# A decayed-attention and gated-MLP kernel on one core: the first loads put in another order, and one product with w_k moved ahead of the last two weighings

## Chip, cores and metric

The kernel runs on one NeuronCore of a Trainium2 chip. The metric is the device time of one execution in microseconds (us), as the median over several executions. The engines are PE (TensorE, matmuls), DVE (VectorE), ACT (ScalarE), POOL (GpSimd) and SP (SyncE, which here only issues transfers).

## What is computed

Three layers follow one another. The shapes are batch B = 2, heads H = 8, sequence S = 768, head size D = 64, model size 512 and inner size 1024. Everything is float32.

```python
# 1. attention with decay, in blocks; a state is handed from block to block
intra = (q_b @ k_b.T) * Dmask          # Dmask[i, j] = lam ** (i - j) for i >= j
out_b = intra @ v_b + (q_b * lam_pow) @ kv_state
kv_state = lam ** block * kv_state + (k_b * rev_pow).T @ v_b
# 2. channel mixing on x = the heads side by side
xk = mu_k * x + (1 - mu_k) * x_prev    # x_prev: the token before
xr = mu_r * x + (1 - mu_r) * x_prev
y = sigmoid(xr @ w_r) * (relu(xk @ w_k) ** 2 @ w_v)
# 3. a five-tap causal convolution along the sequence as the gate
z = (sigmoid(conv5(y)) * (y @ w_val)) @ w_out
```

## The kernel before

**The attention.** The 1536 tokens are cut into 12 chunks of 128, six for each sequence, and the chunks are taken in six pairs p = 0 to 5. For a chunk n the work is:

- `scores(n)` on PE (k times q for 8 heads), then `weigh(n)` on DVE, which multiplies by the decay `dec` and writes pT.
- `decay_k(n)` on POOL writes kdec; `update(n)` on PE makes the addition to the state from it; `new_state(n)` on DVE adds it to `faded`, which `fade(n)` on ACT has made from the state before.
- `decay_q(n)` on POOL writes qd; `inter(n)` on PE is qd times the state of chunk n (the one that `new_state(n-1)` wrote), and `attend(n)` on PE adds pT times v in the same PSUM bank. `evacuate_x(p)` on ACT copies a pair's result into x.

**The layers behind it** run in three tiles t of 512 tokens. A product in full precision is three passes over a high and a low part of either factor (`three_pass`): high by high, low by high, high by low, with fp32r operands. So each operand is split first: the high part is a cast on ACT (`high`, `mix_high`, `kk_high`), and the low part a subtraction on DVE (`low`, `mix_low`, `kk_low`) or on POOL (its own `low`). `mix_part` on ACT and `mix` on DVE make xk and xr. `hidden(t, n)`, n = 0 to 7, is xk times a 128-column part of w_k: 12 matmuls. `receptance(t, m)` is the product with w_r, also 12 matmuls, and `value(t, m)` that with w_v, 24 matmuls. `relu` (ACT) and `square` (DVE) lie between `hidden` and `kk_high`, `kk_low`.

**What sets the order.** All of it is written by hand: each engine has one program, and semaphores join them. A wait on an engine holds back everything behind it. What matters here:

- SP issues all large loads in one queue: q and k of chunks 0 and 1, then k with v (`load_kv`) of chunks 0 and 1, then pair by pair, with w_k, w_r and w_v behind them. The small table `prm` (decay bases, mixing and filter coefficients) is loaded from ACT's queue.
- DVE waits for `prm`, makes `dec` by 8 scans, weighs chunk 0, makes `qdec` by 4 scans, then weighs chunk 1.
- POOL decays k of chunks 0 and 1 and then q of chunks 1 and 2. After the last pair it makes the low parts of pieces 1, 2, 3 of w_k, of both pieces of w_r and of all four of w_v, each 128x1024. DVE makes that of piece 0 of w_k.
- In the last pair PE runs `inter(10)`, `inter(11)`, `attend(10)`, `attend(11)` and then the eight `hidden(0, n)`.
- ACT runs `evacuate_x(5)`, which waits for `attend(11)`, then the high parts of w_k piece 3 and of w_r, then the four `mix_part` of xr, which the four `mix` of xr on DVE wait for. Behind those on DVE stand `square(0, 0)` and, in the end, the eight `kk_low` that `value(0, 0)` waits for.
- The last output chunk is made in two parts of 256 columns, so that the first is copied and stored while PE makes the second.

Of the kernel before, what the change touches and what calls it, by code (L numbers as in the profile page):

```python
# [33 lines left out]
OUT_CH = NT * CT  # L34

# [14 lines left out]
def build(nc, prm_in, qk_in, kv_in, w_k, w_v, w_r, w_val, w_out, out):  # L50
    with ExitStack() as ctx:
# [79 lines left out]
        prm_here = sem("prm_here")  # L131
# [16 lines left out]
        wk_lo_first = sem("wk_lo_first")  # L148
# [57 lines left out]
        def _(sp):  # L206
# [46 lines left out]

            for n in range(OUT_CH):
                if n < OUT_CH - 1:
                    sp.wait_ge(out_ready, n + 1)
                    sp.dma_start(out[n * CH:(n + 1) * CH, :], out_sb[n // CT][:, n % CT, :]).then_inc(stored, 16)
                else:
                    for half in range(2):
                        cols = slice(half * DM // 2, (half + 1) * DM // 2)  # L260
                        sp.wait_ge(out_ready, n + 1 + half)
                        sp.dma_start(out[n * CH:(n + 1) * CH, cols], out_sb[n // CT][:, n % CT, cols]).then_inc(stored, 16)
# [3 lines left out]
        def _(pool):  # L266
# [33 lines left out]
            decay_k(1)  # L300
            pool.wait_ge(qdec_ok, PAIRS)
            decay_q(1)
            decay_q(2)
# [8 lines left out]
            for i in range(1, 4):  # L312
                low(wk, wk_raw, i, wk_hi, wk_lo)
# [6 lines left out]
        def _(act):  # L320
# [81 lines left out]
            def evacuate(t, c):  # L402
                n = CT * t + c
                if n < OUT_CH - 1:
                    act.wait_ge(proj_done, n + 1)
                    nc.scalar.copy(out_sb[t][:, c, :], ps[:, bank_of("proj", t, c), :]).then_inc(out_ready, 1)
                else:
                    for half in range(2):
                        cols = slice(half * DM // 2, (half + 1) * DM // 2)
                        act.wait_ge(proj_done, n + 1 + half)  # L410
                        nc.scalar.copy(out_sb[t][:, c, cols],  # L411
                                       ps[:, (bank_of("proj", t, c) + half) % 8, 0:DM // 2]).then_inc(out_ready, 1)

            act.dma_start(prm[:, :], prm_in).then_inc(prm_here, 16)
# [16 lines left out]
            evacuate_x(3)  # L431
            fade(9)
# [3 lines left out]
            for i in range(3):  # L436
# [61 lines left out]
        def _(dve):  # L498
# [95 lines left out]
            dve.wait_ge(dec_ok, H)  # L594
            weigh(0)
            dve.wait_ge(zero_ok, 1)
# [16 lines left out]
            for p in range(2, NP):  # L613
# [16 lines left out]
                if p == 5:  # L630
                    low(wk, wk_raw, 0, wk_hi, wk_lo_first)
# [59 lines left out]
        def _(pe):  # L691
            def three_pass(to, pairs):
                last = len(pairs) - 1
                for i, (left, right) in enumerate(pairs):
                    nc.tensor.matmul(to, left(0), right(0), start=(i == 0), stop=False)  # L695
# [19 lines left out]
            def update(n):  # L715
# [4 lines left out]
                i = n % IN_BUFS  # L720
                pe.wait_ge(kv_here[i], 16 * (n // IN_BUFS + 1))
# [33 lines left out]
            def attend(n):  # L755
                b, c = at(n)
                i = n % IN_BUFS
                pe.wait_ge(kv_here[i], 16 * (n // IN_BUFS + 1))
# [14 lines left out]
            def hidden(t, n):  # L773
# [31 lines left out]
            def value(t, m):  # L805
                if m == 0:
                    pe.wait_ge(kk_lo, FT * (t + 1))
                    pe.wait_ge(wv_lo, 4)
# [3 lines left out]
                            for f in range(FT)]).then_inc(v_done, 1)  # L812
# [16 lines left out]
            def project(t, c):  # L829
# [12 lines left out]
                if CT * t + c == OUT_CH - 1:  # L842
                    halves = [(bank, 0, DM // 2), ((bank + 1) % 8, DM // 2, DM)]
# [15 lines left out]
            update(1)  # L859
            inter(1)  # L860
            attend(1)
            scores(3)
# [9 lines left out]
            for p in range(2, NP):  # L872
# [4 lines left out]
                inter(2 * p + 1)  # L877
                attend(2 * p)
# [4 lines left out]
            for t in range(NT):  # L883
                for n in range(FT):
# [70 lines left out]
```

## Time and profile before

| what | us |
|---|---|
| median of 3 runs (277.58 to 279.51) | 277.77 |
| the profiled execution | 278.59 |
| its span, from the first to the last recorded work | 276.5 |
| what lies around the span | 2.09 |
| PE busy | 268.1 |
| DVE busy | 167.3 |
| ACT busy | 125.3 |
| POOL busy | 48.7 |

The busy time of an engine is an average over stages with different limits. In the first 45 us, the attention, the load queue is full, and all engines work on one another's results. Behind that PE has matmuls of 512 columns to do without a break.

### The profile page before, as it was taken

The numbers are of one execution on the slowest core, as the hardware profiler recorded it, in microseconds if no ns is written. First come the engines' busy times: TensorE is split into PE (matmuls) and PEld (weight loads), VectorE is DVE, ScalarE is ACT, GpSimd is POOL, SyncE is SP. The second block draws the span as 40 slices with busy tenths as digits, with TensorE's granted clock in tenths as the row PEclk, the third lists the DMA queues.
The fourth block names the chain that finished last, engine by engine and source line by source line (L and its number), as shares of the span: only waits on it lengthen the run. The fifth ranks groups of instructions, "written<-read, shape, count | busy, mean of one in ns | idle before, by whom it ended". The sixth has DMA issues, their size and how long they took to land.

```text
span 276.5 us, 4258 instructions
## 1 busy us (share of the span) xinstructions
PE 268.1 (97%) x1740; PEld 225.0 (81%) x1740; DVE 167.3 (60%) x248; ACT 125.3 (45%) x223; POOL 48.7 (18%) x35
## 2 busy tenths in 40 slices
PE   8599988999999999999999999999999999999996
PEld 7589977888888888888888888888888888888885
DVE  4956981899979113455886535337978599425000
ACT  2137668769477213457821143749217305412121
POOL 1677757916900000000000000000000000000000
PEclk9999999999999999999999999999999999999999
DMA  7999995000000000000000000350000000310323
GB/s 253 414 405 409 406 406 229 0 0 2 0 0 0 2 0 0 0 0 2 0 0 0 5 0 0 117 188 0 0 0 2 0 0 0 116 38 0 114 78 114
DMA packets 7506, 22.83 MB, mean 83 GB/s; under 512 B 960, under 2 KB 1216, under 8 KB 7488
## 3 DMA queue, kind: packets, MB, share of 16 engines
q1 hardware_dynamic: 7344, 22.55, 21.1%
q8 instruction: 14, 0.23, 0.3%
q10 hardware_dynamic: 144, 0.02, 0.0%
q14 instruction: 4, 0.03, 0.0%
HBM read 19.42 MB, written 3.15 MB: 82 GB/s over the span
## 4 chain that ended last, share of the span: by engine, by line
PE 94%; DVE 2%; issue 1%; ACT 0%
PE ps L696 28%; PE ps L695 28%; PE ps L697 28%; PE ps L763 4%; PE ps L711 3%; PE ps L750 2%; PE ps L728 1%; DVE qdec L598 1%; DVE pT L505 0%; DVE state L522 0%; ACT out_sb L411 0%; DVE state L519 0%; DVE om L600 0%
## 5 line engine op out<-in xcount | busy, mean ns | idle before, releaser
L695 PE MATMUL ps<-xk_h,wk_h 128*128 128x512 f32 x96 | 37.5, 390 | 0.0
L697 PE MATMUL ps<-xk_h,wk_l 128*128 128x512 f32 x96 | 37.4, 389 | 0.0
L695 PE MATMUL ps<-kk_h,wv_h 128*128 128x512 f32 x96 | 37.3, 389 | 0.0
L696 PE MATMUL ps<-kk_l,wv_h 128*128 128x512 f32 x96 | 37.3, 389 | 0.0
L697 PE MATMUL ps<-kk_h,wv_l 128*128 128x512 f32 x96 | 37.3, 389 | 0.0
L696 PE MATMUL ps<-xk_l,wk_h 128*128 128x512 f32 x96 | 37.3, 389 | 0.0
L568 DVE SCALAR_TENSOR_TENSOR gate<-x,prm,gate 128x512 f32<-128x512 f32 x48 | 32.6, 744 | 0.0
L544 DVE SCALAR_TENSOR_TENSOR kk_f<-ps,ring 128x512 f32<-128x512 f32 x24 | 16.5, 688 | 23.8 <-ACT ring L364 23.8
L381 ACT ACTIVATE gate<-x,prm 128x512 f32<-128x512 f32 x12 | 8.6, 724 | 38.9 <-DVE x L554 38.9
L364 ACT ACTIVATE ring<-ps 128x512 f32<-128x512 f32 x24 | 14.3, 596 | 26.0 <-PE ps L697 26.0
L549 DVE TENSOR_TENSOR kk_l<-kk_f,kk_h 128x512 fp32r<-128x512 f32 x24 | 21.2, 883 | 1.8 <-ACT kk_h L368 1.8
L695 PEld LDWEIGHTS ps<-xk_h,wk_h 128*128 128x128 f32 x96 | 18.0, 188 | 3.9 <-issue 0.2
L695 PEld LDWEIGHTS ps<-kk_h,wv_h 128*128 128x128 f32 x96 | 18.0, 188 | 3.8
L696 PEld LDWEIGHTS ps<-kk_l,wv_h 128*128 128x128 f32 x96 | 18.0, 188 | 3.8
L696 PEld LDWEIGHTS ps<-xk_l,wk_h 128*128 128x128 f32 x96 | 18.0, 188 | 3.7
L697 PEld LDWEIGHTS ps<-xk_h,wk_l 128*128 128x128 f32 x96 | 18.0, 188 | 3.7
L697 PEld LDWEIGHTS ps<-kk_h,wv_l 128*128 128x128 f32 x96 | 18.0, 188 | 3.7
L696 PE MATMUL ps<-w_l,gh 128*128 128x512 f32 (+1 forms) x52 | 19.4, 373 | 0.0
L697 PE MATMUL ps<-w_h,gl 128*128 128x512 f32 (+1 forms) x52 | 19.4, 373 | 0.0
L695 PE MATMUL ps<-w_h,gh 128*128 128x512 f32 (+1 forms) x52 | 19.4, 373 | 0.0
L695 PE MATMUL ps<-xr_h,wr_h 128*128 128x512 f32 x48 | 18.7, 389 | 0.0
L696 PE MATMUL ps<-xr_l,wr_h 128*128 128x512 f32 x48 | 18.7, 389 | 0.0
(72 smaller groups left out, 498.0 us busy)
## 6 DMA issues: line engine op xcount, KB each, us to landing
qk<-in_qk SPq DMA_DIRECT2D x12, 512.0 KB, 11.2
kv<-in_kv SPq DMA_DIRECT2D x10, 512.0 KB, 12.0
out<-out_sb SPq DMA_DIRECT2D x11, 256.0 KB, 2.0
wk_raw<-in_w_k SPq DMA_DIRECT2D x4, 512.0 KB, 12.8
wv_raw<-in_w_v SPq DMA_DIRECT2D x4, 512.0 KB, 11.0
wr_raw<-in_w_r SPq DMA_DIRECT2D x2, 512.0 KB, 14.9
w_raw<-in_w_val SPq DMA_DIRECT2D x2, 512.0 KB, 4.4
w_raw<-in_w_out SPq DMA_DIRECT2D x2, 512.0 KB, 6.8
```

Source lines behind the costliest of these rows:

```text
L364: nc.scalar.activation(ring[:, n % 4, :], ps[:, bank_of("mlp", t, n), :], ACT.Relu).then_inc(relu_ready, 1)
L381: nc.scalar.activation(like(t, gate[t][:, k, :]), x_cols(t, k, HALO), ACT.Copy, scale=prm[:, col:col + 1]).then_inc(tap0, 1)
L544: nc.vector.scalar_tensor_tensor(out=kk_f[:, n, :], in0=ps[:, bank_of("mlp", t, n), :], scalar=0.0, in1=ring[:, n % 4, :], op0=ALU.max, op ...
L549: nc.vector.tensor_tensor(kk[1][:, n, :], kk_f[:, n, :], f32(kk[0][:, n, :]), ALU.subtract).then_inc(kk_lo, 1)
L568: nc.vector.scalar_tensor_tensor(out=like(t, gate[t][:, k, :]), in0=x_cols(t, k, HALO - j), scalar=prm[:, col:col + 1], in1=like(t, gate[t ...
L598: nc.vector.tensor_tensor_scan(qdec[:, a, :], prm[:, LAM_B + a:LAM_B + a + 1].to_broadcast([P, CH]), zeros[:, :], 1.0, ALU.mult, ALU.add). ...
L695: nc.tensor.matmul(to, left(0), right(0), start=(i == 0), stop=False)
L696: nc.tensor.matmul(to, left(0), right(1), start=False, stop=False)
L697: done = nc.tensor.matmul(to, left(1), right(0), start=False, stop=(i == last))
L711: last = nc.tensor.matmul(ps_s[n % 2][row][:, cols], qk[i][rows_of(row), 1, cols], qk[i][rows_of(row), 0, cols], start=True, stop=True)
L750: last = nc.tensor.matmul(place_of(n, row, a), state[rows_of(row), n % 4, a * D:(a + 1) * D], qd[rows_of(row), n % 4, a * P:(a + 1) * P], ...
L763: last = nc.tensor.matmul(place_of(n, row, a), kv[i][:, 1, h * D:(h + 1) * D], pT[:, n % 4, row, a * P:(a + 1) * P], start=(opens(n, False ...
```

## The change

It does six things:

- `prm` is loaded first in SP's queue, and no longer from ACT's.
- v of chunk 0 is a transfer of its own, ahead of k of chunk 0, with its own semaphore; q and k of chunk 2 come ahead of k and v of chunk 1, those of chunk 3 ahead of k and v of chunk 2.
- On POOL `decay_q(1)` goes ahead of `decay_k(1)`; on PE `update(1)` goes behind `attend(1)`. On DVE the wait for the zeros, which the four scans for `qdec` need, stands ahead of `weigh(0)`; the scans stay behind it.
- `hidden(0, 0)` moves into the last pair, between `inter(11)` and `attend(10)`. What it needs moves with it: ACT makes the high part of w_k's piece 0 right behind `evacuate_x(3)`, and POOL makes the low part of piece 0 right behind its last `decay_q`. DVE makes those of pieces 1 and 2 in exchange.
- The first `value` waits for the pieces of w_v one by one.
- The last output chunk is cut at column 384 in place of 256.

```diff
+            sp.dma_start(prm[:, :], prm_in).then_inc(prm_here, 16)
             load_qk(0)
             load_qk(1)
-            load_kv(0)
+            sp.dma_start(kv[0][:, 1:, :], kv_in[0, :, 1:, :]).then_inc(v0_here, 16)
+            sp.dma_start(kv[0][:, 0:1, :], kv_in[0, :, 0:1, :]).then_inc(kv_here[0], 16)
+            load_qk(2)
             load_kv(1)
-            for p in range(1, NP - 1):
+            load_qk(3)
+            load_kv(2)
+            load_kv(3)
+            for p in range(2, NP - 1):
...
             decay_k(0)
-            decay_k(1)
             pool.wait_ge(qdec_ok, PAIRS)
             decay_q(1)
+            decay_k(1)
...
-            for i in range(1, 4):
+            for i in (0, 3):
                 low(wk, wk_raw, i, wk_hi, wk_lo)
...
-            act.dma_start(prm[:, :], prm_in).then_inc(prm_here, 16)
...
             evacuate_x(3)
+            high(wk, wk_raw, 0, wk_here, wk_hi)
             fade(9)
             mix_high(0, 3, 0)
             fade(10)
             evacuate_x(4)
-            for i in range(3):
+            for i in range(1, 3):
                 high(wk, wk_raw, i, wk_here, wk_hi)
...
+            dve.wait_ge(zero_ok, 1)
             weigh(0)
-            dve.wait_ge(zero_ok, 1)
...
                 if p == 5:
-                    low(wk, wk_raw, 0, wk_hi, wk_lo_first)
+                    low(wk, wk_raw, 1, wk_hi, wk_lo_mid)
+                    low(wk, wk_raw, 2, wk_hi, wk_lo_mid)
...
-                if t == 0 and n == 0:
-                    pe.wait_ge(wk_lo_first, 1)
-                elif t == 0 and n % 2 == 0:
-                    pe.wait_ge(wk_lo, n // 2)
+                if t == 0 and n in (0, 6):
+                    pe.wait_ge(wk_lo, n // 6 + 1)
+                if t == 0 and n in (2, 4):
+                    pe.wait_ge(wk_lo_mid, n // 2)
...
                 if m == 0:
                     pe.wait_ge(kk_lo, FT * (t + 1))
-                    pe.wait_ge(wv_lo, 4)
+
+                def piece_of_wv(f):
+                    if t == 0 and m == 0 and f % 2 == 0:
+                        pe.wait_ge(wv_lo, f // 2 + 1)
...
             scores(2)
-            update(1)
             inter(1)
             attend(1)
+            update(1)
             scores(3)
...
                 inter(2 * p)
                 inter(2 * p + 1)
+                if p + 1 == NP:
+                    hidden(0, 0)
                 attend(2 * p)
                 attend(2 * p + 1)
...
-                for n in range(FT):
+                for n in range(1 if t == 0 else 0, FT):
                     hidden(t, n)
```

The last chunk's parts go by `CUTS = (0, 384, DM)` on PE, ACT and SP alike.

On PE, around the last pair, before (ps is PSUM, kv_104 and kv_105 hold chunks 10 and 11; L750 is `inter`, L763 `attend`, L728 `update`, L695 to L697 the three passes):

```order
39 L728 MATMUL ps<-kv_104,kdec 64x64 x8
40 L750 MATMUL ps<-qd,state 64x128 x16
41 L763 MATMUL ps<-pT,kv_104 64x128 x8
42 L763 MATMUL ps<-pT,kv_105 64x128 x8
43 L695 MATMUL ps<-xk_h,wk_h 128x512
```

The same place on PE now (L762 is `inter`, L778 `attend`, L705 to L707 the three passes):

```order
39 L740 MATMUL ps<-kv_104,kdec 64x64 x8
40 L762 MATMUL ps<-qd,state 64x128 x16
41 L705 MATMUL ps<-xk_h,wk_h 128x512
42 L706 MATMUL ps<-xk_l,wk_h 128x512
43 L707 MATMUL ps<-xk_h,wk_l 128x512
44 L705 MATMUL ps<-xk_h,wk_h 128x512
...
52 L707 MATMUL ps<-xk_h,wk_l 128x512
53 L778 MATMUL ps<-pT,kv_104 64x128 x8
54 L778 MATMUL ps<-pT,kv_105 64x128 x8
```

Twelve matmuls of 512 columns now stand between the last `inter` and the last two `attend`, and nothing else moved there.

On ACT, from the evacuation of pair 3 to the mixing for xr, before (x<-ps is `evacuate_x`, faded `fade`, xk_h `mix_high`, wk_h and wr_h `high`):

```order
14 L327 COPY x<-ps 128x4x256
15 L335 ACTIVATE faded<-state,qdec 128x64 x4
16 L358 CAST xk_h<-xk_f 128x512
17 L335 ACTIVATE faded<-state,qdec 128x64 x4
18 L327 COPY x<-ps 128x4x256
19 L341 CAST wk_h<-wk_raw 128x1024 x3
20 L327 COPY x<-ps 128x4x256
21 L341 CAST wk_h<-wk_raw 128x1024
22 L341 CAST wr_h<-wr_raw 128x1024 x2
23 L352 ACTIVATE xr_f<-x,prm 128x512 x4
```

And on ACT now:

```order
13 L334 COPY x<-ps 128x4x256
14 L348 CAST wk_h<-wk_raw 128x1024
15 L342 ACTIVATE faded<-state,qdec 128x64 x4
16 L365 CAST xk_h<-xk_f 128x512
17 L342 ACTIVATE faded<-state,qdec 128x64 x4
18 L334 COPY x<-ps 128x4x256
19 L348 CAST wk_h<-wk_raw 128x1024 x2
20 L334 COPY x<-ps 128x4x256
21 L348 CAST wk_h<-wk_raw 128x1024
22 L348 CAST wr_h<-wr_raw 128x1024 x2
23 L359 ACTIVATE xr_f<-x,prm 128x512 x4
```

One of the three casts of w_k has moved up, ahead of `fade(9)`. The chain from `evacuate_x(5)` (row 20 of either) to the mixing for xr is as before.

## Rows read from the trace of the kernel before

**Rows 1.** Windows: busy us (and instructions) of each engine, granted clock, DMA share, GB/s
```profile
45.20:273.90 228.70, 228.70 (x1020) 189.81 (x1020) 135.30 (x188) 102.83 (x172) 22.39 (x9) 1.00 0.07 23
```
**Rows 2.** PE's timeline, 0 to 46 us: start, duration, line, operation, count, idle before
```profile
4.59 2.06 PE L711 MATMUL ps<-qk 64*128 64x128 f32 x32
8.41 1.09 PE L763 MATMUL ps<-pT,kv 128*64 128x128 f32 x16 [1.77 <-DVE pT L505]
...
10.40 1.16 PE L711 MATMUL ps<-qk 64*128 64x128 f32 x16 [0.43 <-DMA qk<-in_qk]
...
13.04 0.67 PE L750 MATMUL ps<-qd,state 64*64 64x128 f32 x16 [0.86 <-DVE state L519]
...
42.00 1.75 PE L763 MATMUL ps<-pT,kv 128*64 128x128 f32 x26
44.56 0.60 PE L763 MATMUL ps<-pT,kv 128*64 128x128 f32 x6 [0.80 <-issue]
45.08 0.50 PE L695 MATMUL ps<-xk_h,wk_h 128*128 128x512 f32 x1
```
**Rows 3.** DVE's timeline, 4 to 66 us
```profile
4.31 2.63 DVE L592 TENSOR_TENSOR_SCAN dec<-prm,ident 128x128 f32<-128x128 f32 x8 [3.11 <-DMA prm<-in_prm]
...
8.18 2.94 DVE L598 TENSOR_TENSOR_SCAN qdec<-prm,zeros 128x128 f32<-128x128 f32 x4
...
38.43 1.55 DVE L535 TENSOR_TENSOR xk_l<-xk_f,xk_h 128x512 fp32r<-128x512 f32 x2
40.84 0.42 DVE L522 TENSOR_TENSOR state<-faded,ps 128x256 f32<-128x256 f32 x1 [0.85 <-PE ps L728]
...
49.70 7.69 DVE L529 SCALAR_TENSOR_TENSOR xr_f<-x,om,xr_f 128x512 f32<-128x512 f32 x4 [6.11 <-ACT xr_f L352]
57.31 0.68 DVE L544 SCALAR_TENSOR_TENSOR kk_f<-ps,ring 128x512 f32<-128x512 f32 x1
57.91 0.68 DVE L535 TENSOR_TENSOR xr_l<-xr_f,xr_h 128x512 fp32r<-128x512 f32 x1
...
65.72 2.30 DVE L549 TENSOR_TENSOR kk_l<-kk_f,kk_h 128x512 fp32r<-128x512 f32 x1
```
**Rows 4.** POOL's timeline, 34 to 65 us
```profile
34.97 1.39 POOL L273 TENSOR_TENSOR kdec<-kv,dec 128x512 f32<-128x512 f32 x1 [1.28 <-DMA kv<-in_kv]
36.33 2.50 POOL L285 TENSOR_TENSOR qd<-qk,qdec 128x512 f32<-128x512 f32 x2
43.36 7.20 POOL L292 TENSOR_TENSOR wk_l<-wk_raw,wk_h 128x1024 fp32r<-128x1024 f32 x3 [4.52 <-ACT wk_h L341]
50.51 5.67 POOL L292 TENSOR_TENSOR wr_l<-wr_raw,wr_h 128x1024 fp32r<-128x1024 f32 x2
64.49 11.41 POOL L292 TENSOR_TENSOR wv_l<-wv_raw,wv_h 128x1024 fp32r<-128x1024 f32 x4 [8.31 <-ACT wv_h L341]
```
**Rows 5.** ACT's timeline behind the last pair
```profile
45.19 1.02 ACT L327 COPY x<-ps 128x1024 f32<-128x1024 f32 x1 [0.96 <-PE ps L763]
46.10 1.05 ACT L341 CAST wk_h<-wk_raw 128x1024 fp32r<-128x1024 f32 x1
```
**Rows 6.** All engines' timeline around the first product with w_v
```profile
76.38 0.68 DVE L549 TENSOR_TENSOR kk_l<-kk_f,kk_h 128x512 fp32r<-128x512 f32 x1
...
77.87 0.39 PE L695 MATMUL ps<-kk_h,wv_h 128*128 128x512 f32 x1
```
**Rows 7.** The end: matmuls of 256 columns, the last copy, and transfers with us to landing
```profile
273.50 0.28 PE L695 MATMUL ps<-w_h,gh 128*128 128x256 f32 x1
...
273.62 0.28 PE L696 MATMUL ps<-w_l,gh 128*128 128x256 f32 x1
...
274.06 0.37 ACT L411 COPY out_sb<-ps 128x256 f32<-128x256 f32 x1 [1.06 <-PE ps L697]
```
**Rows 8.** Transfers issued from 260 us on: count, KB each, us from issue to landing
```profile
out<-out_sb SPq DMA_DIRECT2D x5, 256.0 KB, 2.0
out<-out_sb SPq DMA_DIRECT2D x2, 128.0 KB, 1.7
```

More of the change, by code:

```diff
@@ L34 @@
 OUT_CH = NT * CT
+CUTS = (0, 384, DM)
 LAM_A, LAM_B, MU, CONV = 0, H, H + PAIRS, H + PAIRS + 2 * KT
@@ L128, in build @@
         f32 = lambda z: z.bitcast(F32)
-        prm_here = sem("prm_here")
+        prm_here, v0_here = sem("prm_here"), sem("v0_here")
         qk_here = [sem(f"qk_here{i}") for i in range(IN_BUFS)]
@@ L147, in build @@
             sem(z) for z in "wk_hi wk_lo wr_hi wr_lo wv_hi wv_lo w2_hi w2_lo".split()]
-        wk_lo_first = sem("wk_lo_first")
+        wk_lo_mid = sem("wk_lo_mid")
         (xk_part, xk_full, xk_hi, xk_lo, xr_part, xr_full, xr_hi, xr_lo) = [
@@ L259, in _ @@
                     for half in range(2):
-                        cols = slice(half * DM // 2, (half + 1) * DM // 2)
+                        cols = slice(CUTS[half], CUTS[half + 1])
                         sp.wait_ge(out_ready, n + 1 + half)
@@ L408, in evacuate @@
                     for half in range(2):
-                        cols = slice(half * DM // 2, (half + 1) * DM // 2)
+                        cols = slice(CUTS[half], CUTS[half + 1])
                         act.wait_ge(proj_done, n + 1 + half)
                         nc.scalar.copy(out_sb[t][:, c, cols],
-                                       ps[:, (bank_of("proj", t, c) + half) % 8, 0:DM // 2]).then_inc(out_ready, 1)
-            act.dma_start(prm[:, :], prm_in).then_inc(prm_here, 16)
+                                       ps[:, (bank_of("proj", t, c) + half) % 8, 0:CUTS[half + 1] - CUTS[half]]).then_inc(out_ready, 1)
             act.wait_ge(warm_ok, 1)
@@ L691, in _, with three_pass @@
         def _(pe):
-            def three_pass(to, pairs):
+            def three_pass(to, pairs, ahead=None):
                 last = len(pairs) - 1
                 for i, (left, right) in enumerate(pairs):
+                    if ahead:
+                        ahead(i)
                     nc.tensor.matmul(to, left(0), right(0), start=(i == 0), stop=False)
@@ L720, in update @@
                 i = n % IN_BUFS
+                if n == 0:
+                    pe.wait_ge(v0_here, 16)
                 pe.wait_ge(kv_here[i], 16 * (n // IN_BUFS + 1))
@@ L757, in attend @@
                 i = n % IN_BUFS
-                pe.wait_ge(kv_here[i], 16 * (n // IN_BUFS + 1))
+                if n == 0:
+                    pe.wait_ge(v0_here, 16)
+                else:
+                    pe.wait_ge(kv_here[i], 16 * (n // IN_BUFS + 1))
                 pe.wait_ge(p_ready, 2 * n + 2)
@@ L811, in value @@
                            [(lambda z, f=f: wv[z][:, f * DM + m * P:f * DM + (m + 1) * P], lambda z, f=f: kk[z][:, f, :])
-                            for f in range(FT)]).then_inc(v_done, 1)
+                            for f in range(FT)], piece_of_wv).then_inc(v_done, 1)
             def val(t, m):
@@ L842, in project @@
                 if CT * t + c == OUT_CH - 1:
-                    halves = [(bank, 0, DM // 2), ((bank + 1) % 8, DM // 2, DM)]
+                    halves = [((bank + i) % 8, CUTS[i], CUTS[i + 1]) for i in range(2)]
                     pe.wait_ge(out_ready, CT + 1)
```

## The prediction

> **What bounds the kernel now.** I read the windows by stage first, then PE's timeline of the attention, then those of DVE, POOL and ACT. In the windows the reader is to see that PE is busy for all of the 228.70 us from 45.20 to 273.90 at full clock (1.00, that is 2.4 GHz) [rows 1]. Nothing can be won there but by starting earlier. On PE's timeline the attention holds few gaps: 1.77 us before `attend(0)`, 0.43 before `scores(2)`, 0.86 before `inter(1)`, and one of 0.80 without a releaser inside `attend(11)` [rows 2]. So the head can give about 3 us in all. The later chain matters as much: the last `kk_low` ends at 77.06, and the first product with w_v, which waits for it, starts at 77.87 [rows 6]. PE has only 0.81 us of slack there. Whoever makes DVE later than that takes from PE what the head gave.
>
> **A behaviour that decides the sum.** Some DVE operations are slow when POOL works beside them. A subtraction or a `mix` of 128x512 takes 0.68 to 0.75 us alone [rows 3]. While POOL makes low parts of w_r, four `mix` take 7.69 us, and a `kk_low` takes 2.30 us while POOL makes low parts of w_v [rows 3]. A low part on POOL costs 7.20 / 3 = 2.40 us with DVE idle and 5.67 / 2 = 2.84 against those `mix` [rows 4]. 2.84 is 2.40 and most of a `mix`: the two take turns, one operation each, and whoever comes while the other runs waits for all of it. The two `mix_low` at 38.43 take 1.55 us [rows 3], 0.3 more than two alone, since the last `decay_q` ends at 38.83 [rows 4]. `weigh`, `new_state` and `square`, with one operand in PSUM, do not slow down.
>
> The Trainium skill says the same on its page "SBUF — State Buffer", section "Who interferes with whom": the port pair that VectorE and GpSimd share is an exclusive lock, taken by a VectorE operation with two SBUF inputs against a GpSimd one that reads SBUF, and issue order decides who blocks. It speaks against a low part moved in front of DVE's `mix_low`. With proportional sharing in its place, `mix_low(3)` and the low part would each be somewhat slower, and the sum would be that of the second rival.
>
> **The change, part by part.**
>
> *The first loads.* `prm` landed for a start of the `dec` scans at 4.31 [rows 3]. First in its queue, I take 1.7 us from issue, as a small transfer at the end [rows 8], so about 2.7; the bound above is 4.3 and 0.4. The scans then end near 5.4, but `weigh(0)` also needs `scores(0)`, which starts at 4.59 [rows 2] and takes 1.03: start at 5.7 in place of 6.95. The `qdec` scans (8.18, 2.94 us for four, against 0.33 each for the eight `dec` scans, 2.63 / 8) lie beside two `decay_k` [rows 3]; with one, I take 1.4 to 2. All other loads come up to 0.4 us later. v of chunk 0 lands near 7.7, so `attend(0)` goes from 8.41 to about 7.8. `inter(1)` can start behind `scores(2)`, near 11.1 in place of 13.04, and `update(1)`, which filled a gap before, now costs 0.65 behind it. That leaves 1.3 us, and later loads (chunk 5's q and k, at a steady 405 GB/s or so) take back 0.4. I say PE reaches the last pair 0.9 us earlier, bounds 0 and 1.7.
>
> *The product in the last pair.* `inter(11)` ends at 42.0 [rows 2], so PE would get to `hidden(0, 0)` at 41.1. It needs three things.
> - POOL's low part of piece 0. k of chunk 10 lands at 34.97, which is a load and no gap of PE's [rows 4]; I take 35.3. One `decay_k` (1.05) and two `decay_q` (2.50) end near 39.1 with the small collisions, and 2.40 makes 41.5 at the earliest.
> - `mix_low(3)` on DVE, and `inter(11)` needs `new_state(10)`, which stands behind it on DVE. Before, the two `mix_low` started at 38.43 and met only the end of POOL's work [rows 3]. I leave their start at 38.5: what PE gives DVE in pairs 3 and 4 is lost again, since `mix(3)` and `mix_low(0)` now fall on `decay_q(8)` and `decay_q(9)`. Now `mix_low(2)` waits for the last `decay_q` (39.1) and ends at 39.65. POOL's low part has meanwhile been issued and has the next turn, 39.65 to 42.05. `mix_low(3)` waits for it, to 42.6. `new_state(10)` (0.4) follows, to 43.0, `inter(11)` (0.65) to 43.7.
> - The high part on ACT (1.0) is done by 36, hidden behind `evacuate_x(3)`.
>
> So `hidden(0, 0)` starts at 43.7, takes 12 x 0.227 = 2.7 and 0.1 for the change of operands, and the two `attend` take 2.1 (42.00 to 45.15 is 3.1, less the 0.80 gap [rows 2], which the waits ahead of it should cover; 0 to 0.8). They end at 48.6. `hidden(0, 1)` starts at 48.6, where before it was 45.1 + 2.7 = 47.85: PE is now 0.75 late instead of 0.9 early. The price of the wait alone is 43.7 - 41.1 = 2.6.
>
> *What stands behind the last `attend`.* ACT's chain hangs on `attend(11)`: `evacuate_x(5)` at 45.19, the cast of piece 3 at 46.10 [rows 5], the first `mix` at 49.70 [rows 3]. It moves from 45.15 to 48.6, by 3.45. Against that, POOL has three low parts left (piece 3, w_r twice) where it had five. Piece 3 can start at 48.6 + 1.95 = 50.55 and ends at 52.95. The first w_r part takes the next turn to 55.35, a `mix` goes in to 55.9, the second part to 58.2, and the other three `mix` end at 60.05. `square(0, 0)` was at 57.31 [rows 3], so this is +2.75. From there to the last `kk_low` DVE runs without a gap, by the same pattern against the four low parts of w_v. The last `kk_low` ends at 77.06 + 2.75 = 79.8, and `value(0, 0)` starts at 79.9 in place of 77.87 [rows 6]: **+2.0 us**. PE itself would be there at 48.6 + 29.9 = 78.5. The waits for w_v piece by piece change nothing, since `kk_low` is later than POOL's last part (75.9 and 2.75).
>
> *The last chunk.* Matmuls of 256 columns start every 0.12 us [rows 7], those of 512 every 0.227. By that line 384 columns cost 0.173 and 128 cost 0.067, and 12 of each make 2.88, as 24 x 0.12 did. The last copy falls from 0.37 [rows 7] to some 0.26, and the transfer, 2.0 at 256 KB and 1.7 at 128 KB [rows 8], to some 1.55: **-0.25 us**. Were 128 columns as slow as 256, it would be +0.4.
>
> **The sum.** +2.0 - 0.25 = +1.75. On the profiled execution's 278.59 (its span of 276.5 and 2.09 around it) this gives 280.34. That execution lies 0.82 above the median of 277.77, so I forecast **279.5 us**, 0.6% slower, which is within the 1% (2.8 us) that a measurement here can tell from no change.
>
> **The rivals.**
> - *`mix_low(3)` gets its turn ahead of POOL's low part.* Then `mix_low(2)` must come between the two `decay_q`, so the state before it must be done by 37.85, 0.7 earlier than I reckon. For it: PE is 0.9 early. Against it: the collisions named. POOL's part then ends at 42.5, the last `attend` at 47.5, `square(0, 0)` moves by 1.6, `value(0, 0)` starts at 78.75, +0.9, and with the end +0.65: 278.4.
> - *It is faster.* The place is POOL's low part of piece 0. If k of chunk 10 lands no later and nothing collides, it ends at 34.97 + 1.05 + 2.5 + 2.4 = 40.95, `hidden(0, 0)` starts at 41.1, and the last `attend` ends at 46.0. POOL's two saved parts then cancel ACT's 0.85, `value(0, 0)` waits until 77.2, -0.65, and with the end -0.9: 276.9. It decides for faster from the point where the last `attend` ends before 46.6. The 7.69 us of the four `mix` [rows 3] speak against the absence of collisions.
> - *Slower by over 1%.* k of chunk 10 comes 1 us later, through the issue order or two small transfers for one, and the 128 columns do not speed up: 1.75 + 1.0 + 0.65 = +3.4: 281.2.
> - *The new order of loads does nothing at all.* Then PE comes to the last pair 0.9 later and still waits at `inter(11)`: the sum stays, and this needs no time of its own.
>
> **How the numbers follow.** I give the forecast 0.45, the first rival 0.28, the faster one 0.16, the slow one 0.11. The range reaches from the faster rival (276.8) to the forecast and the 1 us of a later load (280.6). Faster by over 1% would be under 275.0, more than all of PE's gaps that the change touches can give: 0.01. Slower by over 1% is the last rival: 0.11. Within 1%: 0.88.
>
> **What would show it.** In the changed trace PE should have a gap of about 2.6 us before the second half of the last `inter`, released by `new_state(10)` on DVE, and DVE's second `mix_low` of that pair should take over 2 us beside POOL's first low part. The last `attend` should end near 48.6, `square(0, 0)` start near 60, and PE should wait over 1 us before the first product with w_v, for `kk_low`. `attend(0)` should start near 7.8 and `inter(1)` near 11.1. I am wrong if the first product with w_v starts before 77.9, or if PE waits nowhere behind the head.

## The result and the profile after

| | before | changed |
|---|---|---|
| median of six runs, us | 278.38 | 280.66 |
| ratio, with its 95% interval | 1 | 1.0087 (1.0061 to 1.0112) |
| profiled execution, us | 278.59 | 281.52 |
| its span, us | 276.5 | 279.6 |

The change makes the kernel slower by 0.9%, or 2.28 us by the medians and 2.93 by the two profiled executions. The direction was forecast, and so was the chain by which it comes; the size was 1.75. 280.66 lies 0.06 above the range. The three further runs of before put its median at 278.38, 0.6 above the one that the forecast was added to. The profiled execution of the changed kernel was the slowest of its six, 0.86 above their median; what its profile shows of the head is therefore not what every execution does.

PE's timeline of the changed kernel answers to [rows 2]:

```profile
8.02 1.09 PE L778 MATMUL ps<-pT,kv 128*64 128x128 f32 x16 [0.83 <-DMA kv<-in_kv]
...
11.67 0.67 PE L762 MATMUL ps<-qd,state 64*64 64x128 f32 x16
...
17.79 2.44 PE L721 MATMUL ps<-qk 64*128 64x128 f32 x32 [1.25 <-DMA qk<-in_qk]
20.16 1.15 PE L740 MATMUL ps<-kv,kdec 128*64 128x64 f32 x32
...
31.38 0.43 PE L762 MATMUL ps<-qd,state 64*64 64x128 f32 x2
32.12 0.66 PE L762 MATMUL ps<-qd,state 64*64 64x128 f32 x14 [0.32 <-issue]
32.72 1.97 PE L778 MATMUL ps<-pT,kv 128*64 128x128 f32 x32
...
39.65 1.97 PE L778 MATMUL ps<-pT,kv 128*64 128x128 f32 x32
...
43.67 0.67 PE L762 MATMUL ps<-qd,state 64*64 64x128 f32 x16 [0.99 <-DVE state L529]
...
47.25 1.97 PE L778 MATMUL ps<-pT,kv 128*64 128x128 f32 x32
49.15 0.50 PE L705 MATMUL ps<-xk_h,wk_h 128*128 128x512 f32 x1
```

Three places of the kernel before that [rows 2] leave out:

```profile
19.55 1.15 PE L728 MATMUL ps<-kv,kdec 128*64 128x64 f32 x32
...
37.62 0.81 PE L750 MATMUL ps<-qd,state 64*64 64x128 f32 x18 [0.69 <-issue]
38.36 1.97 PE L763 MATMUL ps<-pT,kv 128*64 128x128 f32 x32
```

`attend(0)` is 0.39 us earlier, `inter(1)` 1.37 earlier. But `scores(4)` then waits 1.25 us for q and k of chunk 4, and the `update` behind `scores(5)` starts at 20.16 in place of 19.55: PE is 0.6 us behind. At the `inter` of 31.38 it loses another 0.66 in a gap that nothing in the profile releases: the `attend` behind it starts at 32.72, before at 31.45. It stays 1.3 us behind: `attend(8)` starts at 39.65, where before it started at 38.36. The gap of 0.99 is that at `inter(11)`. The last two `attend` run without the gap of 0.80 and end at 49.15, against 45.1.

DVE's timeline answers to [rows 3]:

```profile
2.56 2.63 DVE L599 TENSOR_TENSOR_SCAN dec<-prm,ident 128x128 f32<-128x128 f32 x8 [1.36 <-DMA prm<-in_prm]
...
7.34 1.36 DVE L605 TENSOR_TENSOR_SCAN qdec<-prm,zeros 128x128 f32<-128x128 f32 x4
...
39.48 3.71 DVE L542 TENSOR_TENSOR xk_l<-xk_f,xk_h 128x512 fp32r<-128x512 f32 x2
43.12 0.41 DVE L529 TENSOR_TENSOR state<-faded,ps 128x256 f32<-128x256 f32 x1
...
53.78 6.98 DVE L536 SCALAR_TENSOR_TENSOR xr_f<-x,om,xr_f 128x512 f32<-128x512 f32 x4 [7.76 <-ACT xr_f L359]
60.69 0.68 DVE L551 SCALAR_TENSOR_TENSOR kk_f<-ps,ring 128x512 f32<-128x512 f32 x1
```

`prm` is there 1.75 us sooner, the `dec` scans run at 2.56, and the `qdec` scans take 1.36 us in place of 2.94 without a `decay_k` beside them. In the last pair the two `mix_low` take 3.71 us in place of 1.55. POOL's timeline shows what they wait for, and answers to [rows 4]:

```profile
36.35 1.06 POOL L280 TENSOR_TENSOR kdec<-kv,dec 128x512 f32<-128x512 f32 x1 [1.13 <-DMA kv<-in_kv]
37.37 2.51 POOL L292 TENSOR_TENSOR qd<-qk,qdec 128x512 f32<-128x512 f32 x2
39.84 2.81 POOL L299 TENSOR_TENSOR wk_l<-wk_raw,wk_h 128x1024 fp32r<-128x1024 f32 x1
51.31 2.41 POOL L299 TENSOR_TENSOR wk_l<-wk_raw,wk_h 128x1024 fp32r<-128x1024 f32 x1 [8.66 <-ACT wk_h L348]
53.68 5.22 POOL L299 TENSOR_TENSOR wr_l<-wr_raw,wr_h 128x1024 fp32r<-128x1024 f32 x2
```

k of chunk 10 came at 36.35, not at 34.97. (SP issued its loads later too, q and k of chunks 10 and 11 from 20.93 and not 20.32, k and v from 24.30 and not 23.49, and SP waits for PE there until the buffers are free: part of the 1.4 us is PE's own lateness come back.) The low part of w_k's piece 0 runs from 39.84 to 42.65 between the two `mix_low`, as forecast. POOL's other low parts begin at 51.31, since ACT makes the cast for the first of them behind the last `attend`; before, POOL began three of them at 43.36.

All engines around the first product with w_v, to set beside [rows 6]:

```profile
79.76 0.68 DVE L556 TENSOR_TENSOR kk_l<-kk_f,kk_h 128x512 fp32r<-128x512 f32 x1
...
80.49 0.50 PE L705 MATMUL ps<-kk_h,wv_h 128*128 128x512 f32 x1 [1.13 <-DVE kk_l L556]
```

The last `kk_low` is 3.38 us later, PE waits for it (the trace puts 1.13 us down to that), and the product starts at 80.49 in place of 77.87: 2.62 us later. Behind it PE has no gap in either kernel. At the end (rows of PE and ACT, beside [rows 7]):

```profile
273.79 0.33 PE L705 MATMUL ps<-w_h,gh 128*128 128x384 f32 x1
...
275.89 0.22 PE L705 MATMUL ps<-w_h,gh 128*128 128x128 f32 x1
...
277.07 0.28 PE L707 MATMUL ps<-w_h,gl 128*128 128x128 f32 x1
277.38 0.27 ACT L418 COPY out_sb<-ps 128x128 f32<-128x128 f32 x1 [0.81 <-PE ps L707]
```

The first and the last matmul of that chunk before:

```profile
270.99 0.28 PE L695 MATMUL ps<-w_h,gh 128*128 128x256 f32 x1
...
273.74 0.28 PE L697 MATMUL ps<-w_h,gl 128*128 128x256 f32 x1
```

Matmuls of 384 columns start every 0.175 us, those of 128 every 0.11. From the first matmul's start to the last one's it is 3.28 us in place of 2.75: 0.53 more. The last copy is 0.10 shorter, and what follows it in the span 0.16. That is 0.27 us lost at the end.

### The profile page after: what moved, and what is told of

Its sections match the earlier page's. It is cut to its first block, busy times and chain, and to the rows that moved or that the text cites. A ratio compares the mean times of both kernels' runs of the same rounds, so it can differ in the third digit from the quotient of the medians.

```text
span 279.6 us, 4259 instructions
## 1 busy us (share of the span) xinstructions
PE 269.9 (97%) x1740; PEld 225.6 (81%) x1740; DVE 168.8 (60%) x249; ACT 125.6 (45%) x223; POOL 46.1 (16%) x34
## 4 chain that ended last, share of the span: by engine, by line
PE 78%; DVE 11%; DMA 4%; SPq 2%; issue 2%; ACT 1%; ACTq 0%
PE ps L705 24%; PE ps L706 24%; PE ps L707 24%; DMA qk<-in_qk 4%; DVE kk_l L556 3%; DVE xr_f L536 2%; PE ps L778 2%; PE ps L721 2%; DVE kk_f L551 2%; PE ps L762 1%; PE ps L740 1%; DVE xk_f L536 1%; DVE xr_l L542 1%; SPq L216 1%; SPq L221 1%
## 5 line engine op out<-in xcount | busy, mean ns | idle before, releaser
L705 PE MATMUL ps<-kk_h,wv_h 128*128 128x512 f32 x96 | 37.5, 390 | 1.1 <-DVE kk_l L556 1.1
L705 PE MATMUL ps<-xk_h,wk_h 128*128 128x512 f32 x96 | 37.6, 392 | 0.0
L707 PE MATMUL ps<-kk_h,wv_l 128*128 128x512 f32 x96 | 37.3, 389 | 0.0
L707 PE MATMUL ps<-xk_h,wk_l 128*128 128x512 f32 x96 | 37.3, 389 | 0.0
L705 PEld LDWEIGHTS ps<-kk_h,wv_h 128*128 128x128 f32 x96 | 18.0, 188 | 5.3 <-DVE kk_l L556 1.6
L705 PEld LDWEIGHTS ps<-xk_h,wk_h 128*128 128x128 f32 x96 | 18.0, 188 | 4.1 <-issue 0.3
L707 PEld LDWEIGHTS ps<-xk_h,wk_l 128*128 128x128 f32 x96 | 18.0, 188 | 3.7
L707 PEld LDWEIGHTS ps<-kk_h,wv_l 128*128 128x128 f32 x96 | 18.0, 188 | 3.7
L707 PE MATMUL ps<-w_h,gl 128*128 128x512 f32 (+2 forms) x52 | 19.6, 376 | 0.0
L706 PE MATMUL ps<-w_l,gh 128*128 128x512 f32 (+2 forms) x52 | 19.6, 376 | 0.0
L705 PE MATMUL ps<-w_h,gh 128*128 128x512 f32 (+2 forms) x52 | 19.5, 375 | 0.0
L705 PE MATMUL ps<-xr_h,wr_h 128*128 128x512 f32 x48 | 18.7, 389 | 0.0
```

The costliest lines, as they stand in the source:

```text
L706: nc.tensor.matmul(to, left(0), right(1), start=False, stop=False)
L707: done = nc.tensor.matmul(to, left(1), right(0), start=False, stop=(i == last))
```

## The experiments

Each ran in several rounds beside the kernel before on the same chip; ratios are to before, with the 95% interval.

### The move in the last pair alone (pair_only)

The kernel before, with the move alone. Its main lines are shown; the low parts on DVE, PE's waits for the parts of w_k and the waits for w_v piece by piece are those of the change as well:

```diff
             evacuate_x(3)
+            high(wk, wk_raw, 0, wk_here, wk_hi)
...
-            for i in range(1, 4):
+            for i in (0, 3):
                 low(wk, wk_raw, i, wk_hi, wk_lo)
...
                 inter(2 * p + 1)
+                if p + 1 == NP:
+                    hidden(0, 0)
                 attend(2 * p)
```

> The kernel before plus only the move in the last pair (hidden(0, 0) ahead of the last two attends, high part of w_k piece 0 behind evacuate_x(3), its low part on POOL, pieces 1 and 2 on DVE, waits for w_v piece by piece). Loads, head and last cut as before. My theory, that this move alone makes the loss: the first product with w_v starts 2.0 to 2.6 us later than the 77.87 of before, and the time is 1.8 to 2.6 us above before (ratio 1.0065 to 1.0095). Rival, that the new order of loads makes it (PE waits 1.25 us for q and k of chunk 4 in the changed kernel): within 0.5 us of before.

Measured: 279.59 us against 278.13, ratio 1.0050 (1.0038 to 1.0062), so +1.46. This is more than the rival said and less than my theory. In its profile PE waits 1.25 us at `inter(11)` and 1.13 before the first product with w_v, as in the changed kernel; that product starts at 79.00, 1.1 us later than before and not the 2.0 to 2.6 that I expected. So the move alone costs about 60% of the loss.

### The new head alone (head_only)

The kernel before, with the new order of loads (`prm` and the cut transfer with it), the new order on POOL, DVE and PE, and the waits for w_v piece by piece.

> The kernel before plus only the new order of the first loads and of the head on POOL, PE and DVE (and the waits for w_v piece by piece). My theory: PE gains about 1.1 us by 15.5 us and loses it again and 0.6 more at the wait for q and k of chunk 4, since the load queue is full; the last pair comes 0.6 us later, so +0.3 to +0.7 us. Rival, that the loads make the loss: +2 us and more. Rival, that the head gains: -0.5 to -1 us.

Measured: 279.40, ratio 1.0045 (1.0028 to 1.0061), so +1.27: twice what I expected, and far from a gain. PE did not wait for q and k of chunk 4 in this profile, so that wait is not the whole cause. It shows gaps that before does not have. PE's timeline of this run:

```profile
24.80 0.44 PE L760 MATMUL ps<-qd,state 64*64 64x128 f32 x6
25.54 1.08 PE L760 MATMUL ps<-qd,state 64*64 64x128 f32 x26 [0.29 <-issue]
...
31.37 1.22 PE L760 MATMUL ps<-qd,state 64*64 64x128 f32 x16
```

### The cut back at 256 (undo_cut)

```diff
-CUTS = (0, 384, DM)
+CUTS = (0, DM // 2, DM)
```

> The changed kernel with the last chunk cut at 256 again. The matmuls of 128 columns start every 0.11 us in the changed kernel's trace, not every 0.067. Theory: 12 x 0.173 + 12 x 0.11 = 3.4 in place of 2.9, less 0.2 for a shorter copy and transfer, so this run is 0.3 us below the changed kernel. Rival, my forecast of the cut: 0.25 us above it.

Measured: 280.33, ratio 1.0074 (1.0061 to 1.0087), against 1.0087 for the changed kernel. That is 0.33 us less by the medians, but the two intervals overlap, so the times alone do not show it. The profiles do: here the last chunk's matmuls take 2.76 us (273.00 to 275.76), in the changed kernel 3.28. The three single prices, 1.46, 1.27 and 0.33, add to 3.1 us, above the 2.28 together; with intervals of up to 0.7 us on these numbers the excess may be noise.

The profiled execution of this run was at its median (280.37 and 280.33), and its head and last pair are those of the changed kernel. PE does not wait for q and k of chunk 4 in it, and k of chunk 10 comes at 35.45. DVE's and PE's timeline:

```profile
39.65 2.84 DVE L542 TENSOR_TENSOR xk_l<-xk_f,xk_h 128x512 fp32r<-128x512 f32 x2
...
79.75 0.50 PE L705 MATMUL ps<-kk_h,wv_h 128*128 128x512 f32 x1 [1.13 <-DVE kk_l L556]
```

`attend(8)` is as late as in the changed kernel's profile (39.81), but POOL's low part is issued ahead of both `mix_low`, they take 2.84 us and not 3.71, PE does not wait at `inter(11)`, and the product with w_v starts 1.88 us later than before, not 2.62.

### The product back behind the last attends (pe_back)

```diff
                 inter(2 * p + 1)
-                if p + 1 == NP:
-                    hidden(0, 0)
                 attend(2 * p)
```

The low part of piece 0 stays on POOL, and PE makes `hidden(0, 0)` as the first of the eight again.

> The changed kernel with hidden(0, 0) put back behind the last two attends; the moves on ACT, POOL and DVE stay. If the length of ACT's chain behind the last attend is what costs (the product's 2.8 us in front of it), the last attend ends 2.8 us earlier than the 49.2 of the changed kernel, PE no longer waits for kk_low, and the first product with w_v starts near 79.0 in place of 80.5: 1.2 to 1.6 us below the changed kernel. If only the collision of the low part on POOL with mix_low costs, it is within 0.3 us of the changed kernel, since that collision stays.

Measured: 279.04, ratio 1.0034 (1.0021 to 1.0046), 1.6 us below the changed kernel (1.5 by the ratios). PE still waits 1.16 us at `inter(11)` here, and still the time falls: its first product with w_v starts at 78.86 with no wait. So most of the move's price is not the wait in the last pair. It is that the last `attend`, on which ACT's chain hangs, comes about 3 us later (it ends at 49.15 in the changed kernel and at 46.08 here).

### ACT's casts ahead of the last evacuation (act_early)

```diff
-            evacuate_x(5)
             high(wk, wk_raw, 3, wk_here, wk_hi)
             for i in range(2):
                 high(wr, wr_raw, i, wr_here, wr_hi)
+            evacuate_x(5)
```

The edit is made in the changed kernel.

> The changed kernel with ACT's casts of w_k piece 3 and of w_r ahead of evacuate_x(5), where ACT idles for 4.7 us, so that POOL's low parts start some 4 us earlier and the mixing for xr on DVE follows the last attend by 1.6 us in place of 4.6. Theory, that the chain behind the last attend (ACT, POOL's turns, kk_low) holds up the first product with w_v: PE's wait of 1.13 us there goes, and the time is 1.0 to 1.3 us below the changed kernel. Rival, that only PE's late arrival at the last pair costs: no difference (within 0.3 us).

Measured: 279.19, ratio 1.0031 (1.0016 to 1.0047), 1.5 us below the changed kernel. The last `kk_low` starts at 74.10 in place of 79.76, and PE reaches the product with w_v at 78.43 and does not wait:

```profile
74.10 0.68 DVE L556 TENSOR_TENSOR kk_l<-kk_f,kk_h 128x512 fp32r<-128x512 f32 x1
...
78.43 0.39 PE L705 MATMUL ps<-kk_h,wv_h 128*128 128x512 f32 x1
```

This shows the chain in another way: the last `attend`, ACT's casts, POOL's low parts in turns with the four `mix`, `kk_low`, and then PE.

### Three edits of the head (loads_act, prm_sp, cand_a)

loads_act is head_only with `prm` on ACT's queue. prm_sp is the kernel before with `prm` first on SP's. cand_a is the kernel before with decay_q(1) and update(1) moved as in the change, nothing cut, and this load order:

```diff
             load_kv(0)
+            load_qk(2)
             load_kv(1)
-            for p in range(1, NP - 1):
+            load_qk(3)
+            load_kv(2)
+            load_qk(4)
+            load_kv(3)
+            load_qk(5)
+            load_kv(4)
+            load_kv(5)
+            for p in range(3, NP - 1):
```

> The kernel before plus the new head, but with prm on ACT's queue as before. Theory, that prm ahead of q and k in SP's queue holds back all loads behind it: k of chunk 10 lands near 35.0 again (35.7 in the run with the whole new head), and the time is 0.8 to 1.3 us below that run, equal to before within 0.4. Rival, that the transfer cut in two (v and k of chunk 0) or the new order holds them back: as slow as the run with the whole new head, +1.0 to +1.4.

> The kernel before with one edit: prm first in SP's queue. Theory, that this holds back the loads: +0.4 to +1.2 us, and k of chunk 10 lands 0.4 us or more later than 34.97. Rival: the earlier scans win, -0.5 to -1.5 us.

> The kernel before with prm left on ACT's queue and no transfer cut in two, decay_q(1) ahead of decay_k(1), update(1) behind attend(1), and a load order in which q and k of chunks 2 to 5 each come ahead of the k and v of the chunk before. Theory, that the head wins where no load is held back: inter(1) starts near 12.0 in place of 13.04, scores(4) does not wait, and the time is 0.4 to 1.2 us below before. Rival, that the full load queue caps the head whatever its order: within 0.3 us of before.

Measured: loads_act 1.0015 (0.9997 to 1.0033), prm_sp 1.0016 (0.9999 to 1.0034), cand_a 1.0009 (0.9988 to 1.0030). None is distinguishable from before, and none wins anything. Between them they tell two things. First, taking `prm` out of SP's queue brings head_only from 1.0045 to 1.0015, 0.8 us with an uncertainty of 0.7; k of chunk 10 lands at 35.00 again and not at 35.68. In the new head, then, `prm` ahead of the loads costs more than the earlier scans are worth: SP begins to issue q and k at 1.17 and not at 0.73. In the kernel before (prm_sp) the same is not clear of noise. Second, a head that is early at 15 us is not early at the end. Compare PE's timeline of loads_act with that of before:

```profile
22.15 2.06 PE L719 MATMUL ps<-qk 64*128 64x128 f32 x32
24.14 0.44 PE L760 MATMUL ps<-qd,state 64*64 64x128 f32 x6
25.15 1.08 PE L760 MATMUL ps<-qd,state 64*64 64x128 f32 x26 [0.57 <-issue]
...
30.98 1.22 PE L760 MATMUL ps<-qd,state 64*64 64x128 f32 x16
32.12 1.97 PE L776 MATMUL ps<-pT,kv 128*64 128x128 f32 x32
```

The same stretch of the kernel before:

```profile
22.94 2.06 PE L711 MATMUL ps<-qk 64*128 64x128 f32 x32
24.92 1.10 PE L750 MATMUL ps<-qd,state 64*64 64x128 f32 x32
...
30.77 0.75 PE L750 MATMUL ps<-qd,state 64*64 64x128 f32 x16
31.45 1.97 PE L763 MATMUL ps<-pT,kv 128*64 128x128 f32 x32
```

The first is ahead by 0.79 us at `scores(6)` (22.15 against 22.94). Inside the next `inter` it has a gap of 0.57 that nothing releases, and at the `inter` at 30.98 sixteen matmuls take 1.22 us where before they take 0.75. Behind them it is 0.67 us late.

### The move without its chain (pair_early), and without POOL's turn (pair_dve)

pair_early is pair_only with the edit of act_early. pair_dve differs from it in this alone, with PE's waits for the parts to match:

```diff
-            for i in (0, 3):
+            for i in range(1, 4):
                 low(wk, wk_raw, i, wk_hi, wk_lo)
...
-                    low(wk, wk_raw, 1, wk_hi, wk_lo_mid)
-                    low(wk, wk_raw, 2, wk_hi, wk_lo_mid)
+                    low(wk, wk_raw, 0, wk_hi, wk_lo_mid)
```

> The run with only the move in the last pair (1.0050 of before), now also with ACT's casts of w_k piece 3 and of w_r ahead of evacuate_x(5). Theory, that the whole loss of the move sits in the chain behind the last attend: PE's wait of 1.1 us before the first product with w_v goes and the time is within 0.4 us of before; the wait of 1.25 us for new_state(10) at inter(11) stays. Rival, that PE's wait in the last pair costs as well: still 0.6 to 1.2 us above before.

> As the run pair_early, but with the low part of w_k piece 0 on DVE behind new_state(10), as in the kernel before, and pieces 1 to 3 on POOL. The only difference is that no low part on POOL can come between DVE's two mix_low of the last pairs. If the turn that POOL takes there costs: mix_low takes 1.6 us for two, PE waits at most 0.3 us at inter(11), the last attend ends near 46.4, and the time is 0.7 to 1.2 us below pair_early and below before. If it costs nothing: equal to pair_early within 0.3 us.

Measured: pair_early 278.28, ratio 0.9988 (0.9979 to 0.9997); pair_dve 278.27, ratio 0.9981 (0.9971 to 0.9992). With ACT's casts moved, the product in the last pair no longer costs anything. (ACT's edit was not run alone in the kernel before, so how much of the 0.12% gain is its own is not shown.) DVE's timeline of pair_early, the two `mix_low`:

```profile
37.93 3.73 DVE L537 TENSOR_TENSOR xk_l<-xk_f,xk_h 128x512 fp32r<-128x512 f32 x2
```

PE's timeline of pair_early, the second half of the last `inter`:

```profile
42.14 0.67 PE L755 MATMUL ps<-qd,state 64*64 64x128 f32 x16 [1.26 <-DVE state L524]
```

DVE's timeline of pair_dve, the same two `mix_low`:

```profile
38.02 1.57 DVE L537 TENSOR_TENSOR xk_l<-xk_f,xk_h 128x512 fp32r<-128x512 f32 x2
```

PE's timeline of pair_dve, the last `inter` in one piece and the last two `attend`:

```profile
40.30 1.35 PE L754 MATMUL ps<-qd,state 64*64 64x128 f32 x32
...
45.03 1.97 PE L767 MATMUL ps<-pT,kv 128*64 128x128 f32 x32
```

POOL's low part between the two `mix_low` makes 3.73 us out of 1.57, and PE's wait of 1.26 at `inter(11)` goes with it. In the profiles this brings the first product with w_v from 77.63 to 76.98. Yet the times are the same within the intervals: the expected 0.7 to 1.2 us did not come. The medians differ by 0.01 us and the ratios by 0.2, and the profiled execution of pair_dve (277.70) was 0.57 below its median. A part is plain: PE now waits 0.5 us for DVE's low part of piece 0 in place of `new_state`.

### The loads of w_v later (late_wv), and both in one (dry)

```diff
-            sp.wait_ge(att_done, IN_BUFS)
+            sp.wait_ge(att_done, NCH)
             sp.wait_ge(update_done, updates(IN_BUFS - 1))
             for i in range(4):
                 load_weight(wv_raw, w_v, i, wv_here)
```

dry has this and the edit of act_early, both in the kernel before.

> The kernel before with one edit: SP issues the loads of w_v only behind the last attend (att_done 12 in place of 8), so that the load queue runs dry near 42 us. 
> The kernel before with two edits: the loads of w_v behind the last attend (as in the run late_wv, 0.9988), and ACT's casts of w_k piece 3 and of w_r ahead of evacuate_x(5) (as in act_early). Theory: the first takes PE's gap of 0.80 us out of the last attend, the second takes kk_low out of PE's way (PE waited 0.3 us for it in late_wv), so the first product with w_v starts 0.8 to 1.3 us earlier than before, and the time is 0.8 to 1.3 us below before. Rival: the gains do not add, within 0.5 us of before.

Measured: late_wv 278.27, ratio 0.9988 (0.9977 to 0.9998): 0.33 us by the ratio, less than the 0.4 to 0.8 expected. PE's last `attend` and the first product behind it:

```profile
41.97 1.97 PE L763 MATMUL ps<-pT,kv 128*64 128x128 f32 x32
43.86 0.50 PE L695 MATMUL ps<-xk_h,wk_h 128*128 128x512 f32 x1
```

```profile
q8 instruction: 1, 0.02, 6.9%
```

```profile
q8 instruction: 1, 0.02, 6.3%
```

| trace | packet under way | PE resumes | behind the packet's end |
|---|---|---|---|
| before | 35.09 to 36.20 | 37.62 | 1.42 |
| before | 42.04 to 43.15 | 44.56 | 1.41 |
| late_wv | 35.12 to 36.23 | 37.58 | 1.35 |
| late_wv | 39.52 to 40.62 | no gap | |
| changed | 29.64 to 30.71 | 32.12 | 1.41 |
| changed | 36.47 to 37.58 | 38.91 | 1.33 |
| loads_act | 22.56 to 23.65 | 25.15 | 1.50 |

Of the 32 gaps without a releaser that PE has behind 20 us in the 16 traces, 31 end 1.24 to 1.61 us behind the end of such a packet, and one (before_light) 2.23. In late_wv the packet takes as long as before, 1.1 us, but comes 2.5 us sooner, and the gap is gone. The Trainium skill, "Runtime: NRT & Kernel Launch", section "Instruction fetch mechanics", has refills in blocks of 256 instructions and calls their cost mostly hidden; beside a full load queue it is not hidden here.

dry came to 277.72 against 278.39, ratio 0.9976 (0.9957 to 0.9995). It has the lowest median of the study, 0.67 us below before where 0.8 to 1.3 was expected, but its interval overlaps those of late_wv and pair_dve, so that the two gains add is not shown. PE still meets `kk_low`:

```profile
76.47 0.50 PE L695 MATMUL ps<-kk_h,wv_h 128*128 128x512 f32 x1 [0.27 <-DVE kk_l L549]
```

### Half loads (before_light, head_light)

To see whether the head's gain survives where the queue is not full, the kernel before and loads_act ran with this edit. Of the q, k and v of chunks 8 to 11 only half the columns are loaded, and the rest of the computation works on older data there. (The load of k and v is cut in the same way.)

```diff
-                sp.dma_start(qk[n % IN_BUFS][:, :, :], qk_in[n]).then_inc(qk_here[n % IN_BUFS], 16)
+                end = DM if n < IN_BUFS else DM // 2
+                sp.dma_start(qk[n % IN_BUFS][:, :, 0:end], qk_in[n, :, :, 0:end]).then_inc(qk_here[n % IN_BUFS], 16)
```

> The kernel before, but of the q, k and v of chunks 8 to 11 only the first half of the columns is loaded (the rest of the computation then works on old data there, at the same cost). Theory, that PE's program is fetched beside the load queue: the queue runs dry earlier, the gaps at 36.9 and 43.8 us shrink to less than half together, and the time is 0.5 to 1.3 us below before. Rival: unchanged within 0.3 us.

> The run loads_act (new head, prm on ACT's queue; 1.0015 of before) with the same half loads for chunks 8 to 11. Theory, that the head's gain of 0.5 to 1 us is taken back by fetches beside the full queue: the gaps from 30 us on shrink here too, and a part of the gain survives: 0.2 to 0.8 us below before_light. Rival, that the head's gain is lost to something else (waits for loads, DVE, POOL): at or above before_light, as loads_act is above before.

Measured: before_light 1.0039 (1.0024 to 1.0055), head_light 1.0048 (1.0030 to 1.0066). Both expectations of a gain fell. The gap inside the last `attend` went in both, with 152 and 143 GB/s in the queue from 40 to 45 us, but near 38 us gaps of 0.70 and 0.45 stayed, with the queue still at 353 and 373 GB/s from 35 to 40 us, and before_light has one of 0.70 at 30.9 us that before does not have. And the two `mix_low` at 35.03 in before_light and 34.55 in head_light took 3.43 us in place of 1.28, since POOL's work now fell beside them: DVE was busy without a break from 28 to 40 us, and PE waited 0.74 us at `inter(11)` in both. The pair does not separate the causes that it was made for.

## Why the prediction was right in its chain and short in its size

**The collision in the last pair: right.** `mix_low(3)` waited for POOL's low part as the forecast had it, and `hidden(0, 0)` started at 44.27 (forecast 43.7). PE's wait of 0.99 was smaller than the forecast 2.6 because PE itself came later, and undo_cut's profile, with the same head, has no wait there.

**The chain behind the last `attend`: right, and the main price.** The forecast had 48.6 for the end of `attend(11)`, 60.05 for `square(0, 0)`, 79.9 for the first product with w_v. Measured were 49.15, 60.69 and 80.49: each 0.55 to 0.65 late, so the steps behind the last `attend` were right to 0.1 us. The 0.55 comes from DVE, whose two `mix_low` started at 39.48 and not at 38.5, and took 3.71 where 4.1 was reckoned. (The last two `attend` were put at 2.1 us from a row that gives 2.35, and took 1.90.) pe_back and act_early show that this chain is what costs. pair_early against pair_only (0.9988 against 1.0050) puts its price at some 1.7 us.

**The head: the first failed step.** "I say PE reaches the last pair 0.9 us earlier, bounds 0 and 1.7." PE reached it about 1.3 us later than before, outside both bounds. The start was sized well (`attend(0)` 8.02 for 7.8, `inter(1)` 11.67 for 11.1). Two things were missing. The first 0.6 us went to late loads: `scores(4)` waits 1.25 us for q and k of chunk 4 in this profile, behind a queue that moves a steady 405 GB/s and to which `prm` was added in front. The other 0.66 went to a gap without a releaser at 31 us, and the forecast had no such term: it read one of these gaps from the trace of before (0.80, in `attend(11)`) and passed over that of 0.69 which ends at 37.62. They end 1.2 to 1.6 us behind the arrival of a piece of PE's program (late_wv). In before that piece had come by 28.80, in time; in the changed kernel it came by 30.71. I had excluded a loss there ("The new order of loads does nothing at all" was the worst case), and head_only measured +1.27 us.

k of chunk 10 mattered in another place. It came 1.4 us later in this profile, where 0.3 was taken, and 0.5 later in undo_cut's; with it POOL's low part moves against the `mix_low` (issued at 39.84 here, at 38.97 there). That fits the difference between their 3.71 and 2.84 us, but two profiles do not prove it.

**The last cut: the second failed step.** -0.25 us was forecast, by a straight line through 256 and 512 columns. The spacing at 128 columns is 0.11 us and not 0.067, so the matmuls take 0.53 us more where no difference was reckoned. The shorter copy and transfer give back the 0.26 that was forecast, and +0.27 is left; undo_cut's median agrees (0.33). That was inside the stated bound of +0.4, but it belonged in the sum: the row of 256 columns was the nearest one.

**The sum.** In the profiled execution the first product with w_v is 2.62 us late where +2.0 stood, and the end costs 0.27 where -0.25 stood: 2.9, the difference of the profiles. By the medians the difference is 2.28. That is 0.53 above the forecast 1.75, as much as the last cut was mis-sized, and undo_cut's profile, taken at the median, has the product 1.88 us late where +2.0 stood. So for the common execution the +2.0 was nearly right, but part of that is luck: PE reached the last pair 1.3 to 1.5 us late instead of 0.9 early, and the collision there came out shorter by about as much as DVE came to it late. The other 0.6 us between 279.5 and 280.66 is the median of before.

**What stays open.** Why an early head ends late is half answered. Loads later by `prm` are one part (head_only against loads_act, 0.8 us by the ratios). The other is tied to the arrival of PE's program: in loads_act PE is 0.79 us ahead at 22.15, but the next piece is under way from 22.56 to 23.65, in before from 21.47 to 22.55, and PE stops until 25.15. That PE waits for the piece is read from the times of 32 gaps and from late_wv; why the pieces come later under the new order of loads was not tested.

## What to carry to other kernels

Before a piece of work is moved into a gap of the busiest engine, follow what hangs on the instruction that it now precedes: here 2.8 us in front of the last `attend` delayed a chain over ACT, POOL and DVE that had 0.8 us of slack, and moving three casts ahead of the wait that they did not need took the price away again. Work for GpSimd is not free beside VectorE: look for VectorE operations with two inputs in SBUF in the same stretch, and count one whole operation of the other for each. And a transfer put at the front of a queue that stays full for 40 us delays what stands behind it: 20 KB there cost 0.43 us of issue, and k of chunk 10 came 0.68 us later. A gap of the busiest engine that nothing releases belongs in the sum as well, since it moves with the loads and not with the work.

## What the runs showed of the hardware that was not expected

- TensorE's starts come every 0.227 us at 512 columns, 0.175 at 384, 0.12 at 256 and 0.11 at 128: below 256 columns nearly nothing is gained, here with a new weight load for each.
- A 0.80 us gap of PE beside a load queue of about 390 GB/s vanished when 2 MB of loads were held back (late_wv), though PE waited for none of those loads. The gaps of this kind end 1.24 to 1.61 us (in 31 of 32 cases) behind the arrival of a 16 KB packet of the instruction queue, which in late_wv came 2.5 us sooner.
- A VectorE `mix_low` of 0.68 us took 2.24 to 2.85 us when GpSimd's low part of 128x1024 had its turn first (changed, undo_cut, pe_back, act_early, pair_early). The GpSimd one was 2.81 us long where a `mix_low` was under way as it was issued, and 2.36 where it came first (undo_cut, act_early).
